# q times state as 64x64 products per head, and the logits' sums in 64-column halves

## The diff under test

`q_times_kv` of every tile but the first makes, for each pair of heads and each half of 64 rows of the group, two products of 64x64, one per head, on the row half that holds the head and the column half of the rows. The results of even and odd heads go to two banks, psO and psY, now one tensor psOY. ScalarE's copy and square read both banks head by head. `logits` and the final logits load their weights in two halves of 64 columns. `logit_parts`, which writes psY, waits for the evacuation of the tile's last group.

```diff
--- before.py
+++ after.py
@@ -179,7 +179,9 @@
 
         psAcc = [pb(f"psAcc{m}") for m in range(3)]
         psH = [pb("psH0"), pb("psH1")]
-        psQ, psO, psY = pb("psQ"), pb("psO"), pb("psY")
+        psQ = pb("psQ")
+        psOY = ctx.enter_context(nc.psum_tensor("psOY", [P, 2, 512], F32))
+        psO, psY = psOY[:, 0, :], psOY[:, 1, :]
 
 
 
@@ -701,10 +703,12 @@
                 if is_first(a):
                     nc.scalar.activation(o_sb[:, j, :], FIRST_O[j][:, :], ACT.Square).then_inc(o_set, 1)
                     return
-                nc.scalar.activation(o_sb[:, j, :], psO[:, :], ACT.Copy)
+                by_head = psOY[:, :, 0:CH * D].rearrange("p r (c e) -> p c r e", c=CH)
+                nc.scalar.activation(o_sb[:, j, :].rearrange("p (c r e) -> p c r e", c=CH, r=2), by_head, ACT.Copy)
                 act.wait_ge(ss_set, 3 * a + j)
                 act.wait_ge(x_lo, 3 * a)
-                nc.scalar.activation(sq_sb, psO[:, :], ACT.Square).then_inc(o_set, 1)
+                nc.scalar.activation(sq_sb.rearrange("p (c r e) -> p c r e", c=CH, r=2), by_head, ACT.Square
+                                     ).then_inc(o_set, 1)
 
             def root(a):
                 act.wait_ge(ms_set, a + 1)
@@ -1408,12 +1412,22 @@
                 if a:
                     pe.wait_ge(o_set, 3 * a + j)
                 pe.wait_ge(kv_set, halves)
-                bank = (FIRST_O if is_first(a) else [psO] * TG)[j]
-                src = (first_qT if is_first(a) else [qT] * TG)[j]
-                for bl, _, p0, n in group_place(c, j):
-                    for cc in range(CH):
-                        mm = pe.matmul(bank[p0:p0 + n, cc * P:(cc + 1) * P], src[:, cc, p0:p0 + n],
-                                       kvbd[:, bl, cc, :], start=True, stop=True)
+                if is_first(a):
+                    for bl, _, p0, n in group_place(c, j):
+                        for cc in range(CH):
+                            mm = pe.matmul(FIRST_O[j][p0:p0 + n, cc * P:(cc + 1) * P], first_qT[j][:, cc, p0:p0 + n],
+                                           kvbd[:, bl, cc, :], start=True, stop=True)
+                    mm.then_inc(o_mm, 1)
+                    return
+
+                owner = {p: bl for bl, _, p0, n in group_place(c, j) for p in range(p0, p0 + n, D)}
+                for cc in range(CH):
+                    for p in range(0, P, D):
+                        for r in range(2):
+                            mm = pe.matmul(psOY[p:p + D, r, cc * D:(cc + 1) * D],
+                                           qT[r * D:(r + 1) * D, cc, p:p + D],
+                                           kvbd[r * D:(r + 1) * D, owner[p], cc, r * D:(r + 1) * D],
+                                           start=True, stop=True, tile_position=(r * D, p))
                 mm.then_inc(o_mm, 1)
 
             def x_transpose(a, j):
@@ -1440,8 +1454,9 @@
                 if t:
                     pe.wait_ge(lg_set, TG * t)
                 for m in range(TG):
-                    mm = pe.matmul(psQ[:, m * 2 * E:(m + 1) * 2 * E], parts[:, m * P:(m + 1) * P], adder,
-                                   start=True, stop=True)
+                    for p in range(0, P, D):
+                        mm = pe.matmul(psQ[p:p + D, m * 2 * E:(m + 1) * 2 * E], parts[:, m * P + p:m * P + p + D],
+                                       adder, start=True, stop=True, tile_position=(0, p))
                     mm.then_inc(lg_mm, 1)
 
             def ranks(t):
@@ -1523,6 +1538,8 @@
                     if ahead and g in (1, 2, 3):
                         q_times_kv(ia, ca, g - 1, halves)
                     if before and s == 6:
+                        if ahead:
+                            pe.wait_ge(o_set, 3 * a + 3)
                         logit_parts(t - 1)
                     if before and s == 7:
                         logits(t - 1)
@@ -1630,8 +1647,9 @@
             for m in range(TG):
                 pe.wait_ge(yT_set, 3 * t + m + 1)
                 for cc in range(CH):
-                    mm = pe.matmul(psY[:, m * 2 * E:(m + 1) * 2 * E], tail_yT[m][:, cc, :], wg[:, cc, :],
-                                   start=(cc == 0), stop=(cc == CH - 1))
+                    for p in range(0, P, D):
+                        mm = pe.matmul(psY[p:p + D, m * 2 * E:(m + 1) * 2 * E], tail_yT[m][:, cc, p:p + D],
+                                       wg[:, cc, :], start=(cc == 0), stop=(cc == CH - 1), tile_position=(0, p))
                 mm.then_inc(lg_mm, 1)
             h_unit(0, 1)
             x_units(1, 1, 0)
```

## The computation

```python
kv = np.einsum('bhsd,bhse->bhde', k, v)          # 8 batches, 8 heads, 576 rows, 64 wide
out = np.einsum('bhsd,bhde->bhse', q, kv)        # "q times state"
rms = np.sqrt(np.mean(out * out, axis=-1, keepdims=True) + 1e-06)
x = out / rms * g_norm                           # then turned to (4608, 512)
h = x @ w_in                                     # 512 -> 2048
y = (np.maximum(h, 0) + alpha * np.minimum(h, 0)) @ w_out
logits = y @ w_gate                              # 8 experts; also y @ w_output_gate
e_idx = np.argmax(logits, axis=1)
# each token: gate * sigmoid(eom) * (relu(y @ w1[e]) @ w2[e])
```

## The kernel as it stood

| what | before |
|---|---|
| median of 3 runs | 1448.68 us (1448.04 to 1449.7) |
| profiled execution, its own time | 1445.7 us |
| its span | 1443.9 us |
| mean granted TensorE clock | 0.996 |
| PE busy | 1416.5 us (98%), 8389 records |
| PEld busy | 1229.8 us (85%) |
| DVE busy | 762.2 us (53%) |
| ACT busy | 490.5 us (34%) |
| chain that ended last | PE 91%, DVE 2%, DMA 2%, SPq 2%, ACT 2% |
| q times state into psO, L1415 | 304 records, 38.9 us busy |
| logits' sums, L1443 | 66 records, 8.1 us busy |
| final logits, L1633 | 24 records, 2.8 us busy |

### One profiled run, no edit

One profiled execution on the slowest core, in us unless ns is written; L12 is line 12 of the kernel. 1 busy time (PEld: TensorE's weight loads), 2 busy tenths in 40 slices (PEclk: granted clock), 3 DMA queues, 4 the chain that ended last, 5 costly groups with the idle time before them and its releaser, 6 DMA issues.

```text
span 1443.9 us, 27574 instructions
## 1 busy us (share of the span) xinstructions
PE 1416.5 (98%) x8389; PEld 1229.8 (85%) x8390; DVE 762.2 (53%) x1876; ACT 490.5 (34%) x1032; POOL 127.2 (9%) x143
## 2 busy tenths in 40 slices
PE   7899999999999999999999999999999999999997
PEld 6788889888898989898989898878888888888885
DVE  4587666676666576666676755662141124344411
ACT  4432333323332323232323221442252234354522
POOL 2000000000000000000000000121111111111111
PEclk9999999999999999999999999999999999999999
DMA  7443232213333213333211112532141124344410
GB/s 225 111 102 99 78 99 79 67 45 99 79 95 83 66 46 99 79 89 88 60 52 45 45 45 31 191 118 90 44 147 52 43 91 148 102 154 156 158 43 33
DMA packets 172321, 128.96 MB, mean 89 GB/s; under 512 B 95098, under 2 KB 135690, under 8 KB 172236
## 3 DMA queue, kind: packets, MB, share of 16 engines
q1 hardware_dynamic: 163676, 105.43, 26.7%
q0 software_dynamic: 7872, 21.09, 4.6%
q10 hardware_dynamic: 688, 1.33, 0.2%
HBM read 100.59 MB, written 28.51 MB: 89 GB/s over the span
## 4 chain that ended last, share of the span: by engine, by line
PE 91%; DVE 2%; DMA 2%; SPq 2%; ACT 2%; issue 1%; POOL 0%; POOLq 0%; ACTq 0%; DVEq 0%
PE psAcc L1478 26%; PE psH L1466 26%; PE psAcc L1601 15%; PE psH L1580 15%; PE psO L1590 2%; PE psO L1415 2%; PE psQ L1561 1%; PE psO L1385 1%; SPq L383 1%; SPq L428 1%; DMA lists<-meta,slot 1%; PE psY L1434 1%; DMA AR<-rows,uid 1%; DVE W L1081 0%; PE psQ L1443 0%
## 5 line engine op out<-in xcount | busy, mean ns | idle before, releaser
L1466 PE MATMUL psH<-XG,W 128*128 128x384 f32 x2304 | 434.9, 337 | 3.9 <-DVE W L1083 2.1
L1478 PE MATMUL psAcc<-W,XG 128*128 128x512 f32 x1728 | 435.8, 397 | 0.1
L1466 PEld LDWEIGHTS psH<-XG,W 128*128 128x128 f32 x2304 | 409.7, 188 | 20.6 <-issue 4.5
L1478 PEld LDWEIGHTS psAcc<-W,XG 128*128 128x128 f32 x1728 | 317.2, 188 | 68.5 <-issue 7.8
L780 ACT ACTIVATE XG<-AR 128x128 fp32r<-128x128 f32 (+1 forms) x384 | 132.1, 364 | 538.0 <-DVE AR L1113 537.9
L1580 PE MATMUL psH<-W,XG 128*128 (+1 forms) x996 | 250.4, 400 | 1.1 <-DVE W L1091 0.9
L1601 PE MATMUL psAcc<-W,XG 128*128 (+1 forms) x984 | 242.0, 395 | 0.0
L1110 DVE TENSOR_SCALAR AR<-psH,acol 128x384 f32<-128x384 f32 x192 | 118.4, 617 | 220.9 <-PE psH L1466 215.5
L1580 PEld LDWEIGHTS psH<-W,XG 128*128 128x128 f32 x996 | 180.8, 188 | 38.4 <-DVE W L1091 1.3
L1601 PEld LDWEIGHTS psAcc<-W,XG 128*128 128x128 f32 x984 | 181.6, 188 | 37.3 <-issue 0.6
L1289 DVE TENSOR_TENSOR XG<-psO,XG 128x512 fp32r<-128x512 f32 x82 | 56.6, 690 | 215.4 <-ACT XG L838 215.4
(11 more groups left out here) (206 smaller groups left out, 820.7 us busy)
## 6 DMA issues: line engine op xcount, KB each, us to landing
AR<-in_moe_w_dram SPq DMA_DIRECT2D x68, 512.0 KB, 4.7
AR<-in_k_dram SPq DMA_DIRECT2D x16, 576.0 KB, 4.2
rows<-AR SPq DMA_DIRECT2D x36, 256.0 KB, 2.1
AR<-rows SPq DMA_DIRECT2D x132, 64.0 KB, 2.0
AR<-in_v_dram SPq DMA_DIRECT2D x14, 576.0 KB, 5.9
xr<-AR SPq DMA_DIRECT2D x30, 256.0 KB, 5.5
AR<-xr SPq DMA_DIRECT2D x120, 64.0 KB, 2.0
AR<-in_q_dram SPq DMA_DIRECT2D x112, 48.0 KB, 2.2
```

What stands on the lines that cost most here:

```text
L1466: mm = pe.matmul(psH[f % 2][:, 0:TILE], w_in_v[:, wp, cc, f * P:(f + 1) * P], xT[:, b, xp, cc, :], start=(cc == 0 and (wp, xp) == PARTS[0] ...
L1478: mm = pe.matmul(psAcc[m][:, :], gT[:, f % 2, gp, m * P:(m + 1) * P], w_out_v[:, wp, f, :], start=(f == 0 and (gp, wp) == PARTS[0]), stop= ...
```

## Measured

Run time stayed within half a per cent, down by 0.39%.

| what | before | after |
|---|---|---|
| median, 10 runs each | 1447.26 us | 1441.58 us (1436.33 to 1443.31) |
| ratio | | 0.9961, 95% interval 0.9947 to 0.9975 |
| the same two kernels measured again, 11 and 6 runs | 1447.26 us | 1439.98 us, ratio 0.9954 (0.9940 to 0.9967) |
| profiled execution, its own time | 1445.7 us | 1441.11 us |
| its span | 1443.9 us | 1439.3 us |

The kernel became faster by 0.4% or about 6 us; 13.5 us were forecast. One of the eleven executions of the kernel before in the second set was slow, 8027.9 us, and the ratio leaves it out (the median of the other ten is 1447.04 us). The page of the kernel after, its first part and the chain of waits: TensorE still decides the end.

The account below looks back on a forecast made before the run. TensorE, busy 98% of the span, was taken to bound the kernel. From 1448.7 us, 11 us for q times state and 2.5 of a possible 3.5 us for the logits came off: 1435.2 us, range 1431 to 1442.

Parts of the forecast that it names:

- TensorE bounds the place: Dense stage: TensorE is busy 98% of the span and carries 91% of the chain of waits.
- Eight sets of four quadrant records take 0.48 us: q times state groups: 32 records of 64x64, a set of four starting every 0.06 us as in K times v.
- 0.08 us for entering, 0.25 us saved per ordinary group, 0.95 us per group that spans two batches: q times state: each group takes 0.56 us instead of 0.81 or 1.51; 29 and 4 groups save 11 us.
- strongest way to the other side: Each change between full-array and quadrant products drains some 0.4 us more, logits' halves add 3 us: 1452 us; slower had 0.02.
- The logits' halves save 0.23 us a tile, the final logits 1 us: Logits' sums: column halves side by side take 0.36 us, not 0.59, saving 2.5 us; final logits about 1 of 2.8.
- ScalarE's strided evacuations and the added wait are free: q times state evacuations: ScalarE is 34% busy and nobody waits; the wait ahead of the logits' parts is always met.
- What is saved in the stream arrives at the end: Dense stage: what a side job takes of TensorE is added to the kernel's end almost whole.

## Afterwards

### Why the prediction was wrong

The direction and the bound were right, the gain was less than half of that forecast: 13.5 us were predicted, 5.7 us measured (6.7 when measured again). The 1441.58 us lie just inside the range of 1431 to 1442. The main cause is the price of a visit, that is of leaving full-array products for a job on the quadrants (64x64 parts) or on the column halves of TensorE's array and of coming back: 0.34 us of TensorE's stream every time, where the sum had 0.08 us for q times state and nothing for the logits. In what follows a step is the stretch of the dense stage from one `hidden` job's start to the next, with one side job and `output` in it; without a side job it takes 4.19 us.

- **TensorE bounds the place.** Right. It is busy 98% of the span in both kernels, and what its steps lost in the dense stage came off the start of the last `hidden`: it began at 908.50 us before and at 900.80 us in the second trace of the changed kernel. The changed steps explain 6.1 us of these 7.7. The rest lies mostly in the first tile, where TensorE also waits for other engines and the granted clock of 55 to 60 us was 0.66 before and 0.69 in that trace.
- **Eight sets of four quadrant records take 0.48 us.** Right: with every product made twice the step grew by 0.47 us, from 5.01 to 5.48. Weights of two heads slow nothing; each row half writes a bank of its own, as it does in k times v.
- **0.08 us for entering, 0.25 us saved per ordinary group, 0.95 us per group that spans two batches.** This is the term that failed. The step fell from 5.08 to 5.01 us for an ordinary group and from 5.91 to 5.01 us for the other: 0.07 and 0.90 us. All groups together save 5.4 us where 11 were counted. The prediction took the cost from the first set's slowness inside the job; the visit is also paid in the products before and behind it. The job before was read too low in the same way, from its start to the next job's: an ordinary group took 0.89 us of its step and not 0.81, one that spans two batches 1.72 and not 1.51. That the 0.95 us of the latter came out nearly right is luck, as the two misreadings offset each other there. The prediction's strongest way to the other side, a drain of some 0.4 us more at each change, pointed at the right place: a visit cost 0.26 us more than counted, which took most of the ordinary groups' gain but did not make the kernel slower. With one 64x64 product added in forty steps of the kernel before, each of these took 0.44 us more; with a full-array product in the same places each took 0.21 us more, and 9.0 us lay between the two kernels' medians (1464.12 and 1455.1 us). The number was to be had from the trace before: a step with k times v took 1.39 us more than a bare one, and its 18 sets only 1.05. By the Trainium skill, "TensorEngine Tiling (Array Packing)", Tiling Modes, Key Properties, a change of the tiling mode drains the engine, and independent tiles load and multiply in parallel. The trace agrees with both, with 0.34 us for a visit and 0.058 us for four records, though it shows the price and not the draining itself.
- **The logits' halves save 0.23 us a tile, the final logits 1 us.** The halves do run side by side: 12 records take 0.46 us instead of 0.59 for 6. But the visit is a new one: alone in its step it takes the saving and 0.02 to 0.03 us more (4.84 to 4.87 us), and with k times v behind, which was on part of the array anyway, 0.14 us is left. Eleven tiles save 0.7 us, not 2.5. With the logits' part of the change alone the kernel took 1449.82 us, no less than before (ratio 1.0002, 0.9985 to 1.0019), which excludes the 3.5 us that the halves might have saved. The final logits, one visit for 48 records, saved the forecast 1.0 us. Both parts together save 1.7 us, where the sum had counted 2.5 of a possible 3.5.
- **ScalarE's strided evacuations and the added wait are free.** Right: ScalarE is busy 490.5 us in both kernels, the q times state steps that hold nothing else take 5.01 to 5.03 us without exception, and the step with the logits' parts, where the wait was added, takes 5.16 us in both.
- **What is saved in the stream arrives at the end.** Not whole. The steps and the final logits give 7.1 us. TensorE then waited 4.6 and 5.2 us for gathered rows in the two traces after; in the trace before it waited 1.6 us for them and 0.9 us for weights. In the first trace after, the granted clock was 0.66 over the 5 us behind such a wait. In the second trace about 1.7 us were lost between the last dense step and the end.

What stays open is this last part. With the q times state part of the change alone the kernel took 1446.01 us, 1.8 us less and 3.9 at most, though its steps were 5.4 us shorter; its mean granted clock over 11 runs was 0.9935, against 0.9950 over 27 runs of the kernel before. Within one kernel a clock lower by 0.001 went with 1.2 us more (fitted over all runs), so by this estimate the clock would account for 1.8 us of the missing 3.6. Whether the change brings the lower clock and the longer waits, or they are chance of the gathers' timing, the runs do not settle: the whole change, measured again, had a mean clock of 0.9953, as high as the kernel before.

### What to carry to other kernels

Price a switch to quadrants or column halves by the whole step in which a similar job already sits, from the big product before it to the one behind, and take off its sets: what remains is paid at every visit. Price the job that is replaced in the same way. At 0.34 us a visit the switch paid here for the groups with half-empty products (0.90 us saved) and for 48 records in one go (1.0 us), and hardly or not at all for jobs that took 0.89 us (0.07 us saved) and 0.65 us (0.03 us lost) of their step. Two small jobs on parts of the array, put behind each other in one visit, shared its price (6.19 to 6.05 us).

### What the runs showed of the hardware

- A single 64x64 product between full-array products costs more than a full-array one with four times the weights: 0.44 us against 0.21 us.
- Four 64x64 float32 records on the four quadrants start every 0.058 us, in k times v and in q times state alike. 64-column halves with full rows overlap too: 12 records take 0.46 us, less than the 0.59 us that 6 records of 128 columns took.
- Equal waits need not cost equal clock: after 2.8 us of waiting at the same place the mean granted clock of the next 5 us was 0.66 in one execution and 1.00 in another. Repeated executions of one kernel spread by 10 us (1443.83 to 1453.7), at mean granted clocks of 0.993 to 0.997.
